# Router logits made inside the attention steps, with one score buffer and no read-back

**Trace summary.** The page is one execution under the profiler, slowest core; times in us unless marked ns, Lnnn a source line. Parts: engine busy times, 40 slices in busy tenths (PEclk is TensorE's granted clock), DMA queues, the critical chain, the costliest instruction groups (busy, mean ns, idle before and its releaser), DMA issues. The chain is left out here.

```text
span 730.9 us, 14537 instructions
## 1 busy us (share of the span) xinstructions
PE 693.8 (95%) x5112; PEld 623.1 (85%) x5113; DVE 446.5 (61%) x955; ACT 316.2 (43%) x579; POOL 339.2 (46%) x357
## 2 busy tenths in 40 slices
PE   5979888899999998899999999999999999999997
PEld 4758657799999997789899998998999889999996
DVE  6746657554543574865556788555556976656651
ACT  4858752242330442543434364434343654343333
POOL 5534110533222341164646796545458864646431
PEclk9989998999999999999999999999999999999999
DMA  8973767684753943310101024201011122101002
GB/s 342 338 241 101 263 245 295 219 320 163 273 206 145 350 139 120 119 59 30 58 29 59 30 80 159 79 30 58 29 59 45 43 101 73 57 30 59 30 0 87
DMA packets 41561, 94.35 MB, mean 129 GB/s; under 512 B 5732, under 2 KB 14948, under 8 KB 40352
## 3 DMA queue, kind: packets, MB, share of 16 engines
q1 hardware_dynamic: 38272, 84.97, 33.1%
q0 software_dynamic: 3232, 8.63, 3.4%
HBM read 83.90 MB, written 12.32 MB: 132 GB/s over the span
## 5 line engine op out<-in xcount | busy, mean ns | idle before, releaser
L1465 PE MATMUL prod<-xs_hi,ab_hi 128*128 128x384 f32 x490 | 167.7, 342 | 3.6 <-DVE sig L1275 1.9
L1466 PE MATMUL prod<-xs_hi,ab_lo 128*128 128x384 f32 x490 | 165.6, 338 | 0.0
L1470 PE MATMUL prod<-xs_lo,ab_hi 128*128 128x384 f32 x490 | 126.0, 338 | 0.0
L738 POOL TENSOR_TENSOR w<-u,p_sb 128x384 f32<-128x384 f32 x35 | 35.4, 1010 | 160.3 <-issue 152.4
L1465 PEld LDWEIGHTS prod<-xs_hi,ab_hi 128*128 128x128 f32 x490 | 92.2, 188 | 20.5 <-ACT xs L854 5.1
L1466 PEld LDWEIGHTS prod<-xs_hi,ab_lo 128*128 128x128 f32 x490 | 91.9, 188 | 8.8
L1470 PEld LDWEIGHTS prod<-xs_lo,ab_hi 128*128 128x128 f32 x490 | 89.1, 188 | 0.0
L1494 PE MATMUL out_ps<-o_hi,h_lo 128*128 128x512 f32 x216 | 85.7, 397 | 0.0
L1493 PE MATMUL out_ps<-o_lo,h_hi 128*128 128x512 f32 x216 | 85.6, 396 | 0.0
L1492 PE MATMUL out_ps<-o_hi,h_hi 128*128 128x512 f32 x216 | 85.3, 395 | 0.0
L1434 PEld LDWEIGHTS H_ps<-xgT,w_sb 128*128 128x128 f32 x704 | 80.2, 192 | 2.5 <-DVE xgT L1118 1.7
(11 more groups left out here) (203 smaller groups left out, 1360.9 us busy)
## 6 DMA issues: line engine op xcount, KB each, us to landing
w_sb<-w_dram SPq DMA_DIRECT2D x32, 512.0 KB, 5.0
w_raw<-w_dram SPq DMA_DIRECT2D x32, 512.0 KB, 6.8
ab<-gv_dram SPq DMA_DIRECT2D x36, 384.0 KB, 2.9
ab<-gv_dram SPq DMA_DIRECT2D x36, 128.0 KB, 3.0
xb<-x_rows SPq DMA_DIRECT2D x18, 256.0 KB, 4.4
out_dram<-o_sb SPq DMA_DIRECT2D x18, 256.0 KB, 2.0
k_sb<-kT_dram SPq DMA_DIRECT2D x3, 1280.0 KB, 9.3
v_raw<-v_dram SPq DMA_DIRECT2D x3, 1280.0 KB, 10.2
```

What stands on the lines that cost most here:

```text
L738: g_.tensor_tensor(w5[:], u2[:], p5_sb[:], ALU.add).then_inc(w5_ready, 1)
L1465: mm(dst[:, 0:HB], ab_hi[at][:, w, c], xs_hi[:, x - 1, c], start=(c == 0), stop=False)
L1466: mm(dst[:, 0:HB], ab_lo[at][:, w, c], xs_hi[:, x - 1, c], start=False, stop=False)
L1470: last = mm(dst[:, 0:HB], ab_hi[at][:, w, c], xs_lo[:, x - 1, c], start=False, stop=(c == 1))
```

**Old kernel.**

| what | value |
|---|---|
| time before, median of 3 executions | 727.7 us (726.84 to 730.9) |
| profiled execution (its span) | 730.9 us |
| TensorE busy | 693.8 us, 95% |
| VectorE busy | 446.5 us, 61% |
| ScalarE busy | 316.2 us, 43% |
| GpSimd busy | 339.2 us, 46% |
| TensorE busy, 20 to 40 us / 60 to 80 us / 100 to 110 us / 110 to 120 us | 17.00 / 20.00 / 8.97 / 7.41 us |
| granted TensorE clock, 40 to 60 us / 60 to 80 us / 110 to 120 us | 0.78 / 1.00 / 0.68 |
| DMA moved, 0 to 20 / 20 to 40 / 40 to 60 / 60 to 80 us | 348 / 305 / 234 / 116 GB/s |

**Computes.**

```python
# q, k, v: (4, 8, 576, 64) float32
def _attn_ref(q, k, v):
    scores = scale * q @ k^T
    rel = pos[:, None] - pos[None, :]
    mask_plain = (rel >= 0) & (rel < 32)                      # heads 0 to 3
    mask_dil = (rel >= 0) & (rel < 128) & (rel % 4 == 0)      # heads 4 to 7
    return softmax(where(mask, scores, -1e9)) @ v

def _moe_ref(x, w_skip, w_gate, w1, w2):      # x: (2304, 512), w_gate: (512, 8)
    do_compute = x @ w_skip > 0
    logits = x[do_compute] @ w_gate
    e_idx = argmax(logits); gate_w = softmax(logits)[e_idx]
    y = gate_w * (relu(xc @ w1[e_idx]) @ w2[e_idx])           # w1: (8, 512, 1024)
    out = x; out[do_compute] = xc + y
```

**Patch.** Each attention step's normalised rows (still in SBUF) are transposed by two 128x128 transposes, copied to SBUF by VectorE, and multiplied with the router's weights in plain float32: two products of 64 columns for the plain half (weights padded with zeros to 64 columns), two for the dilated half. They come one and two steps behind the normalisation. Every four steps ScalarE copies the plain partial logits and VectorE the dilated ones, these back in token order; at the end of each batch small products add the two kinds and bring tokens to partitions. The score tiles go from two buffers to one, which frees the PSUM for it. The read-back of `x_rows` and the whole routing pass behind attention go away. Router constants are made at step 3. The eight weight loads of the first expert are issued at steps 24 to 31, the second expert's after the last attention product; the SBUF layout is rearranged for that.

```diff
-X_APART = 2600
...
-ROUTE_W = 17
-ROWS = ((0, TT // 6, 2), (TT // 6, TT // 3, 2), (TT // 3, TT // 2, 2), (TT // 2, 3 * SEQ // P, 3), (3 * SEQ // P, TT, 4))
+PIECES_FROM = 24
+CONSTS_AT = 3
+LOGIT_ROWS = QT + E + 1
+LT_COLS = 4 * QT
+BEHIND = 1400
+PARTS = ((0, 4), (4, 8), (8, NT))
+PART_ENDS = [t1 - 1 for _, t1 in PARTS]
 CREDIT = GROUPS
 IDENT_STEPS = 2
+WEIGHT_STEPS = 10
...
+        w_plain = sb(top, "w_plain", [P, DC // 2, QT])
+        both_kinds = sb(top, "both_kinds", [LOGIT_ROWS, E + 1])
...
+            xoT = sb(att, "xoT", [P, 2, DC // 2, P])
+            logits_t = sb(att, "logits_t", [LOGIT_ROWS, TOK])
...
-            S_ps = [[ps(att, f"S_ps{i}{row}", [P, PAIRED, 2 * P]) for row in range(2)] for i in range(2)]
+            S_bank = [ps(att, f"S_ps{row}", [P, 512]) for row in range(2)]
+            X_bank = ps(att, "X_bank", [P, 512])
             T_ps = [ps(att, f"T_ps{i}", [P, HPK, P]) for i in range(2)]
-            O_ps = [ps(att, f"O_ps{i}", [P, HPK, P]) for i in range(2)]
+            O_even = ps(att, "O_ps0", [P, HPK, P])
+            L_bank = ps(att, "L_bank", [P, 512])
+            O_ps = [O_even, ps(att, "O_ps1", [P, HPK, P])]
+            S_ps = [x[:, 0:PAIRED * KT].rearrange("p (n k) -> p n k", n=PAIRED) for x in S_bank]
+            xoT_ps = X_bank[:, 0:DC // 2 * P].rearrange("p (c q) -> p c q", c=DC // 2)
+            LT_ps = L_bank[:, 0:LT_COLS]
+            L_ps = L_bank[:, LT_COLS:LT_COLS + TT * (E + 1)]
...
+            sp.dma_start(w_route[:].rearrange("p c e -> p (c e)"), w_r).then_inc(route_w_in, 16)
...
-                if s == ROUTE_W:
-                    sp.dma_start(w_route[:].rearrange("p c e -> p (c e)"), w_r).then_inc(route_w_in, 16)
-            sp.wait_ge(rows_in[-1], 16)
-            for n in range(len(pieces)):
+                if PIECES_FROM <= s < PIECES_FROM + 2 * DC:
+                    load_piece(s - PIECES_FROM)
+            sp.wait_ge(o_done, CREDIT + STEPS)
+            for n in range(2 * DC, len(pieces)):
...
-            x_tiles = x_rows.rearrange("(t p) c -> p t c", p=P)
-            for n, (t0, t1, batches) in enumerate(ROWS):
-                for i in range(XO_SLOTS):
-                    pool.wait_ge(xo_stored[i], 16 + stored_by(i, batches * GROUPS))
-                pool.dma_start(x_all[:, t0:t1], x_tiles[:, t0:t1]).then_inc(rows_in[n], 16)
...
+            for i in range(XO_SLOTS):
+                pool.wait_ge(xo_stored[i], 16 + stored_by(i, STEPS))
...
-            attention([(2, copy_pT), (0, exps_of)])
-            def copy_logits(g):
-                t0, t1 = ROUTE_GROUPS[g]
-                act.wait_ge(logits_t_done, g + 1)
-                a.activation(logits_t[:, t0 * P:t1 * P], LT_ps[g % 2][0:2 * (E + 1), 0:(t1 - t0) * P], ACT.Copy).then_inc(logits_t_copied, 1)
-            for g, (t0, t1) in enumerate(ROUTE_GROUPS):
-                for t in range(t0, t1):
-                    act.wait_ge(xrT_done, t + 1)
-                    a.activation(xrT_hi[g % 2][:, :, (t - t0) * P:(t - t0 + 1) * P], R_ps[t % RB], ACT.Copy).then_inc(xr_hi_ready, 1)
-                if g >= 1:
-                    copy_logits(g - 1)
-            copy_logits(len(ROUTE_GROUPS) - 1)
+            def plain_logits(s):
+                b, t = ORDER[s]
+                if t in PART_ENDS:
+                    n = PART_ENDS.index(t)
+                    t0, t1 = PARTS[n]
+                    act.wait_ge(parts_done, s + 1)
+                    a.activation(logits_t[0:QT, b * SEQ + QT * t0:b * SEQ + QT * t1], LT_ps[0:QT, 0:QT * (t1 - t0)], ACT.Copy)\
+                     .then_inc(plain_copied, 1)
+            attention([(7, plain_logits), (2, copy_pT), (0, exps_of)])
...
+            def route_constants():
+                fixed = Chain(dve, route_w_split)
+                dve.wait_ge(ident_made, IDENT_STEPS)
+                dve.wait_ge(route_consts, ROUTE_CONSTS)
+                fixed(v_.memset(both_kinds[:], 0.0))
+                fixed(v_.tensor_copy(both_kinds[0:E + 1], ident[0:E + 1, 0:E + 1]))
+                fixed(v_.tensor_copy(both_kinds[QT:LOGIT_ROWS], ident[QT:LOGIT_ROWS, QT:LOGIT_ROWS]))
+                fixed(v_.memset(ones_e[:], 1.0))
+                fixed(v_.tensor_copy(iota_f[:], iota_i[:]))
+                fixed(v_.tensor_copy(tok_f[:], tok_i[:]))
+                fixed(v_.tensor_scalar(expert_m8[:], iota_f[:, 0:E], float(-E), None, ALU.add))
+                fixed(v_.tensor_scalar(steps128[:], iota_f[:, 0:TT - 1], float(P), float(P), ALU.mult, ALU.add))
+                fixed(v_.memset(w_plain[:], 0.0))
+                dve.wait_ge(route_w_in, 16)
+                fixed(v_.tensor_copy(w_plain[:, :, 0:E + 1], w_route[:, 0:DC // 2]))
+                assert fixed.n == WEIGHT_STEPS
...
+                if s == CONSTS_AT:
+                    route_constants()
...
+                dve.wait_ge(xoT_done, CREDIT + s + 1 - XO_SLOTS)
                 v_.tensor_tensor(xo[:, s % XO_SLOTS], O_ps[s % 2][:, :, 0:HD],
                                  rden[:].unsqueeze(2).broadcast_to([P, HPK, HD]), ALU.mult).then_inc(xo_ready, 1)
-            attention([(4, denominators), (0, maxima_first), (4, invert), (0, maxima_last), (4, normalise)])
-            dve.wait_ge(route_w_in, 16)
-            dve.wait_ge(ident_made, IDENT_STEPS)
-            v_.tensor_copy(w_both[:, :, 0], w_route[:]).then_inc(route_w_split, 1)
-            v_.tensor_copy(w_high[:, :, 0], w_route[:]).then_inc(route_w_split, 1)
-            v_.tensor_scalar(w_high[:, :, 1], w_route[:], 0.0, None, ALU.mult).then_inc(route_w_split, 1)
-            v_.tensor_tensor(both_parts[:], ident[0:2 * (E + 1), 0:E + 1], ident[0:2 * (E + 1), E + 1:2 * (E + 1)], ALU.add)                .then_inc(route_w_split, 1)
-            dve.wait_ge(route_w_split, 1)
-            v_.tensor_tensor(w_both[:, :, 1], w_route[:], w_both[:, :, 0].bitcast(F32), ALU.subtract).then_inc(route_w_split, 1)
-            for t in range(TT):
-                at = (slice(None), slice(None), slice(t % RG * P, (t % RG + 1) * P))
-                dve.wait_ge(xr_hi_ready, t + 1)
-                v_.tensor_tensor(xrT_lo[t // RG % 2][at], R_ps[t % RB], xrT_hi[t // RG % 2][at].bitcast(F32), ALU.subtract)\
-                    .then_inc(xr_ready, 1)
+            def take_xoT(s):
+                dve.wait_ge(xoT_done, CREDIT + s + 1)
+                if s >= 2:
+                    dve.wait_ge(parts_done, s + 1 - 2)
+                v_.tensor_copy(xoT[:, s % 2], xoT_ps).then_inc(xoT_copied, 1)
+            def dilated_logits(s):
+                b, t = ORDER[s]
+                if t in PART_ENDS:
+                    n = PART_ENDS.index(t)
+                    dve.wait_ge(parts_done, s + 1)
+                    in_order = logits_t[QT:LOGIT_ROWS, b * SEQ:(b + 1) * SEQ].rearrange("e (i r) -> e r i", r=DILATION)
+                    for at, many, r, i0 in class_pieces(*PARTS[n]):
+                        i = v_.tensor_copy(in_order[:, r, i0:i0 + many], LT_ps[QT:LOGIT_ROWS, at:at + many])
+                    i.then_inc(dilated_copied, 1)
+            attention([(7, dilated_logits), (4, denominators), (0, maxima_first), (4, invert), (0, maxima_last), (4, normalise),
+                       (5, take_xoT)])
...
-                pe.wait_ge(max_ready, CREDIT + s + 1 - 2)
+                pe.wait_ge(max_ready, CREDIT + s + 1 - 1)
...
-            attention([(0, scores), (2, transpose_p), (3, values)])
-            pe.wait_ge(route_w_split, 5)
-            firsts = [t0 for t0, _, _ in ROWS]
-            def route_product(g, c):
-                t0, t1 = ROUTE_GROUPS[g]
-                if c == 0:
-                    pe.wait_ge(xr_ready, t1)
-                    if g >= 2:
-                        pe.wait_ge(logits_t_copied, g - 1)
-                dst, cols = LT_ps[g % 2][0:2 * (E + 1), 0:(t1 - t0) * P], slice(0, (t1 - t0) * P)
-                mm(dst, w_both[:, c].rearrange("p k e -> p (k e)"), xrT_hi[g % 2][:, c, cols], start=(c == 0), stop=False)
-                i = mm(dst, w_high[:, c].rearrange("p k e -> p (k e)"), xrT_lo[g % 2][:, c, cols], start=False, stop=(c == DC - 1))
-                if c == DC - 1:
-                    i.then_inc(logits_t_done, 1)
-            def transpose_logits(g):
-                pe.wait_ge(logits_t_copied, g + 1)
-                for t in range(*ROUTE_GROUPS[g]):
-                    last = mm(L_ps[:, t * (E + 1):(t + 1) * (E + 1)], logits_t[:, t * P:(t + 1) * P], both_parts[:],
-                              start=True, stop=True)
-                return last
-            for g, (t0, t1) in enumerate(ROUTE_GROUPS):
-                for t in range(t0, t1):
-                    if t in firsts:
-                        pe.wait_ge(rows_in[firsts.index(t)], 16)
-                    if t >= RB:
-                        pe.wait_ge(xr_ready, t - RB + 1)
-                    for c in range(DC):
-                        last = nc.tensor.transpose(R_ps[t % RB][:, c], x_all[:, t, c * P:(c + 1) * P], ident[:])
```

(152 more changed lines are left out.)

**Effect.** Run time went up by 2.5%.

The changed kernel takes 744.97 us (median of 4 executions, 744.22 to 745.33) against 727.57 us for the kernel before (4 executions, 726.84 to 730.9). The ratio on record is 1.0253, 95% interval 1.0202 to 1.0303 (the two medians alone give 1.0239): it is slower, by 17.4 us. The span in the profile of before, 730.9 us, is longer than its median time, though a span is otherwise some 1.7 us shorter than its time (742.5 and 744.22 us for the changed kernel).

A forecast was written before the change was run, and what follows sets the result against it. In the first 88 us arrival of keys and TensorE's own order of work bind, then a routing pass of 25.9 us; 727.7 - 22.4 + 9.9 + 2.5 = 717.7 us, range 711 to 726.

The forecast's parts named there:

- routing pass taken away: Behind attention: the 25.9 us from last normalised rows to first use of logits go, but for a tail; 22.4 us gained.
- 18 steps that grow by 0.55 us: Attention steps of batches 2 and 3: added transposes, products and seams are paid in full, 9.9 us.
- the other 18: Attention steps of batches 0 and 1: 2.5 us of growth left exposed, the constants at step 3 included.
- four small products cost about 0.15 us: TensorE in each attention step: the four logit products add about 0.15 us, by sixteen value products in 0.62 us.
- the two transposes: TensorE in each attention step: two added transposes take about 0.3 us, since four hold a slot of 0.57 us.
- the waits for keys absorb most of the growth: Batches 0 and 1: TensorE's 7.8 us of waits for keys hide most added work, leaving 2.5 us exposed.
- the tail from the last rows to their logits: After attention: transposes, copies, products and products into token order for the last rows still take 3.5 us.
- The single score buffer should not bind: Attention steps: VectorE's 0.42 us copy fits where it idles 0.35 us in the longer step, so one buffer costs nothing.
- The rival that was named: Attention: score buffer and copy tie TensorE and VectorE in series; 36 steps grow 0.85 us, 736 us; slower given 0.10.

**Why the prediction was wrong.**

The forecast was 717.7 us, range 711 to 726, from 727.7 - 22.4 (routing pass taken away) + 9.9 (18 steps that grow by 0.55 us) + 2.5 (the other 18). Measured were 744.97 us against 727.57, so slower by 17.4 where 10 were to be gained.

**The main cause is the shape of the logit products' weights.** They alternate between 64 and 9 columns, and each change of shape costs some 0.10 to 0.14 us: two instructions of one kind hold TensorE for 0.26 or 0.21 us, four of a kind for 0.37 or 0.33, so two are some 0.12 us of work and the rest is the seam. The four products hold TensorE for 0.94 us a step. With the dilated weights padded by zeros to 64 columns, and nothing else changed, they hold it for 0.39 us and the kernel takes 727.85 us against 726.66 for the kernel before, ratio 0.9982 to 1.0053: the slowdown comes with the 9-column shape. With the products only sorted by shape, 0.70 us and 735.7 us. The padded run gains twice over: the seams between products are gone, and plain and dilated products, which write different halves of the partitions, start 0.01 us apart. From 0.94 to 0.70 us is the price of two changes of shape; from 0.70 to 0.39 that of one more, and about 0.2 us from running side by side (an estimate: a pair starts every 0.06 us, where two instructions one after the other take 0.12). The last of the four seams, to the scores behind with their 64x64 weights, is there in the padded kernel too: 0.21 us from the last pair to the scores. So some two thirds of what the padding saves in a step are seams and a third is running side by side. The Trainium skill, page "TensorEngine Tiling (Array Packing)", section Key Properties, says that "Changing tiling mode (not just tile) drains the TensorE", and that different tiles can work in parallel. By that rule, the trace agrees on both: 9 columns against 64 make a seam, while alternating between the two halves with 64 columns makes none.

**Step that failed: four small products cost about 0.15 us, priced by the sixteen value products in 0.62 us.** It failed twice. The row that I took the price from is one shape throughout, and its products lie by turns in the two halves, the best case; the products to be added were of two shapes. And x16 in that row counts instructions, of which a float32 product makes two, so four products are eight: even in one shape they take 0.39 us. A step of this kind grew from 1.68 to 2.68 us, not by 0.55. The rest of the step was not far off: the two transposes add 0.22 us (0.30 was taken), and the group of values behind gives 0.16 us back, which the sum did not have, as its seam moved into the next slot. With the padded weights the step grows by 0.22 + 0.39 - 0.16 = 0.45 us, near the 0.55 of the forecast, but by luck: the products still cost more than twice their price, and two smaller terms made up for it.

**Step that failed: in batches 0 and 1 the waits for keys absorb most of the growth, 2.5 us stay.** The profile of before has 7.8 us of waits for keys in two pieces, the longest 5.3. The 5.3 us stand between the start of the program and the first scores, and are there unchanged after; the other 2.5 lie at the fourth step. Neither is behind a step that grows. The first scores of batch 2, weight loads, before and after:

```profile
47.29 0.37 PEld L1312 LDWEIGHTS S_ps<-k_sb,q_sb 64*64 64x64 f32 x16
```

```profile
56.88 0.37 PEld L1344 LDWEIGHTS S_ps<-k_sb,q_sb 64*64 64x64 f32 x16
```

That is 9.6 us lost, not 2.5, and more by a profile without the long pauses: in the kernel before with one score buffer alone those scores start at 45.47 us, 11.4 us before the changed kernel's. Doing the products twice says the same: 34.2 us came out, 0.95 for each of all 36 steps.

**Step that failed: the tail from the last rows to their logits is 3.5 us.** It is 7.8, which makes the gain 18.1 us instead of 22.4. Transposes come one step and products two steps behind, so the products of three steps are gone through behind the last normalised rows; the last of them wait until the previous sums are copied out of its buffer (0.99 us idle at 119.20), and the ten instructions into token order take 2.28 us. In that stretch, 120 to 140 us, the mean granted clock is 0.75, between the 2.4 and the 1.2 GHz level; at the full clock, in the padded run, the ten took 1.25 us. There the whole tail is 4.9 us.

**The single score buffer should not bind.** This was said of every step. Right for the steady steps, where VectorE waits 1.09 us for scores; wrong for the first ones. Put alone into the kernel before, it makes 731.02 us of 726.66 (ratio 1.0016 to 1.0100), TensorE waits 4.4 us for maxima in the first steps, and the scores of the fourth start 1.6 us later.

**A term that was left out: turning the logits of the first three batches to token order.** The sum had these products in the tail alone. In the first three batches they stand between two steps and hold TensorE for 0.99, 1.21 and 0.99 us, 3.2 us together.

**The rival that was named had the direction, not the reason.** It put the growth at 0.85 us a step and the time at 736 us, because the single score buffer and the extra copy would tie VectorE and TensorE in series. In the steady steps TensorE alone is the chain: VectorE's waits for scores got longer, not shorter.

The sum with the measured terms, up to the first use of logits: -18.1 (pass less tail), +9.6 (batches 0 and 1, the score buffer included), +18.2 (from there to the last normalised rows: 58.57 us against 40.38) gives 9.7 us, as the timelines show. That is less than the 17.4 us of the medians, because the profile of before has 5.8 us of pauses in TensorE, and a lower clock behind them, where the changed kernel's has 0.4 us. The kernel before with one score buffer has 0.9 us of them in its profile, and against it the sum closes: last rows at 81.84 us against 115.45, so 33.6 us more, and from there to the logits 26.9 us against 7.8, so 19.0 less. Logits come 14.6 us later, and the median times, 731.02 and 744.97 us, lie 14.0 apart. The score buffer alone adds the 4.4 us before that, with an interval of 1 to 7.

Even without the fault there is no gain. With the padded weights the kernel takes 727.85 us, which is still outside the forecast's range. A step grows by 0.45 us, the last rows come 20.7 us later than before (108.40 us against 87.67), and the logits at 113.3 us, against 113.6 (both profiles have about 6 us of pauses): moving the work from a pass with some slack into steps where TensorE has none paid it back one for one. That the early loads of expert weights help was not predicted and is not seen: from logits to the first expert product it is 19.2 us before and 19.7 after.

**What to carry to other kernels.**

Before small products are put into a full TensorE pipeline, look at the shapes on either side of each: here instructions of one shape issued every 0.03 to 0.06 us, a change between 64 and 9 columns cost 0.10 to 0.14 us, and zeros that made the columns equal were cheaper than the change. Not every change of shape costs: values of 96 or of 128 rows, with 64 columns both, held their slot ahead of the 128-row products equally long, 0.46 and 0.47 us. Take a price per instruction only from a row whose neighbours have the shape that yours will have, and count how many instructions a product makes. A wait can absorb new work only if it stands behind that work in time: ask where it is before spending it. And before two profiles are compared stage by stage, look whether one of them has pauses that the other lacks.

**What was not expected of the hardware.**

TensorE pauses inside a group, with no semaphore between. Timeline of the kernel before, weight loads of one group of value products, and then the stretches 30 to 36, 36 to 42 and 42 to 48 us (length, busy time and instructions of PE, PEld, DVE, ACT, POOL; then granted clock, DMA share and GB/s):

```profile
35.53 0.42 PEld L1336 LDWEIGHTS O_ps<-v_one,pT_sb 96*64 96x64 f32 x11 [0.17 <-issue]
39.09 0.40 PEld L1336 LDWEIGHTS O_ps<-v_one,pT_sb 96*64 96x64 f32 x5 [3.13 <-issue]
```

```profile
30.00:36.00 6.00, 6.00 (x152) 4.98 (x151) 4.44 (x39) 5.34 (x17) 3.64 (x6) 1.00 0.97 320
36.00:42.00 6.00, 3.00 (x38) 2.19 (x37) 1.65 (x12) 1.71 (x6) 2.43 (x4) 0.71 0.75 237
42.00:48.00 6.00, 6.00 (x118) 4.87 (x115) 2.93 (x24) 4.10 (x14) 2.31 (x4) 0.72 0.53 148
```

Eleven instructions, 3.13 us of nothing, then the other five; the DMA engines were 97% busy just before, and the granted clock fell behind the pause. A second pause, of 2.07 us, ends at 54.47 us. The padded kernel has one of 4.03 us in a group of scores, ending at 42.36 us, and a clock of 0.50 from 42 to 48 us. Up to 125 us such waits of TensorE come to 5.8 us in the profile of before, 6.1 in the padded kernel's, 0.9 in that of one score buffer alone and 0.4 in the changed kernel's. Busy DMA engines alone do not make a pause: with one score buffer they were 97% and 98% busy from 42 to 48 and from 48 to 54 us, and TensorE was busy throughout. The executions of the kernel before spread from 721.41 to 732.35 us in one session; that these pauses make the spread fits, but is not shown, since each kernel has one profile. What TensorE lacks in them was not tried.
